# Two low passes of a matmul group moved to the two row halves of the TensorE array

## The chip, the cores and the metric

The kernel runs on one core of one Trainium2 chip. The metric is device time in microseconds, from the start of the program to its end. Each kernel is timed in several runs, and one execution is recorded by the hardware profiler. TensorE (PE in the rows) multiplies matrices, its weight loads (PEld) are listed apart, DVE is VectorE, ACT is ScalarE, POOL is GpSimd, and SP issues every DMA.

## The reference

```
x  = softmax(q @ agents.T * s) @ (softmax(agents @ k.T * s) @ v)     # 12480 tokens, 49 agents, width 128
h  = x @ moe_w_in                                                    # 128 -> 2048
g  = (a0 + a1*h + a2*h^2 + a3*h^3) / (1 + |b0|*|h| + |b1|*h^2 + 1e-6)
x1 = g @ moe_w_out                                                   # 2048 -> 128
r  = max(x1 @ moe2_w_in, 0)
y  = (s2 * r*r + b2) @ moe2_w_out                                    # the output, 12480 x 128
```

## The kernel before, in words

The prologue, some 77 us, computes the agents' attention over all keys, `agent_v`, and folds it into the first layer: `aw = agent_v @ moe_w_in` has 49 rows and 2048 columns, so the first layer of a token is its 49 softmax weights times `aw`. To keep precision with the fast fp32r matmul, `aw` is split into a high part `aw_hi` and the rest `aw_lo`. Both stand twice in a tile of 113 rows, on rows 0 to 48 and on rows 64 to 112 (`LO_ROW` is 64, `STACK` 113). The softmax weights of a tile of 480 tokens are split in the same way and stacked: in `q_att` rows 0 to 48 hold the high parts, rows 64 to 112 the rests. One pass of `q_att` over `aw_hi` thus adds up high times high and rest times high, and one over `aw_lo` the two products with the low weights.

Then come 26 tiles of 480 tokens, each cut into 8 slots (`PAIRS`), 208 slots in all. A slot takes two chunks of 128 hidden columns (c = 0 and 1) through both layers, software-pipelined. `slot()` of each engine writes out its part: slot n computes on PE the hidden values of layer one for slot n (L371 and L372 into the PSUM tile `hid1`, one bank for each chunk, two buffers), the output matmul of layer one for slot n-3 (L383, plain fp32, two matmuls that each run as two passes), layer two's hidden values for slot n-12 (L404, L405, L406, three fp32r passes for each of two chunks) and layer two's output for slot n-14 (L431). In slot 1 of a tile PE also computes the scores of the next tile (L278), and in slot 6 it turns the next tile's split softmax weights (L285); ACT then copies them to `q_att` (L479), two buffers, one for each parity of the tile. ACT and DVE compute the rational function between (L496 to L522, L632 to L658), POOL squares layer two's hidden values (L696).

Every engine works through its own list in the order written, and semaphores carry what waits for what. PE waits in a slot for `w_ready` (DVE has read the `hid1` buffer of two slots before), `g_ready`, `relu_ready` and `sq_ready`, and in a tile's first slot for `q_att_ready`. SP's list holds all transfers in one queue: the loads of the prologue, then for each pair of tiles the load of `q` for tile t+4 (L253) and the store of tile t's output (L257).

Each matmul carries a tile of the array, which follows from the rows and columns of its weights: nearly all use the whole array, 128 rows by 128 columns. In the prologue L327 (49 weight columns) and L338 use 64 columns of it, L314 (one row) 32 rows, and L340 (49 rows) 64 rows.

Of the kernel before, what the change touches and what calls it, by code (L numbers as in the profile page):

```python
# [28 lines left out]
F32 = mybir.dt.float32  # L29
F32R = mybir.dt.float32r  # L30
# [4 lines left out]
N_AG = 49  # L35
TILE = 480
BLK = 120
TILES = N_TOK // TILE
TB = TILE // BLK
CHUNKS = FF // 128  # L40
PAIRS = CHUNKS // 2
# [7 lines left out]
LO_ROW = 64  # L49
STACK = LO_ROW + N_AG  # L50
# [28 lines left out]
def build(nc, qT, kT, v, agT, w_in1, w_out1, a, b, w_in2, w_out2, s2, b2, outT):  # L79
    ctx = ExitStack()  # L80
    with ctx:
        def sb(name, shape, dt=F32):
            return ctx.enter_context(nc.sbuf_tensor(name, shape, dt))

        def sem(name):
            return ctx.enter_context(nc.semaphore(name))
# [30 lines left out]
        aw_hi = sb("aw_hi", [STACK, FF], F32R)  # L117
        aw_lo = sb("aw_lo", [STACK, FF], F32R)
# [15 lines left out]
        q_wgt = sb("q_wgt", [BLK, TB, N_AG])  # L134
        q_split = sb("q_split", [BLK, TB, STACK])
        q_att = sb("q_att", [STACK, 2, TILE], F32R)
        x1 = sb("x1", [D, TILE])
        x1_hi = sb("x1_hi", [D, 2, TILE], F32R)
        x1_lo = sb("x1_lo", [D, 2, TILE], F32R)
# [2 lines left out]
        hid1 = ctx.enter_context(nc.psum_tensor("hid1", [128, 2, 2, BANK], F32))  # L142
# [16 lines left out]
        win1_landed, wout1_landed = sem("win1_landed"), sem("wout1_landed")  # L159
        win2_landed, wout2_landed = sem("win2_landed"), sem("wout2_landed")  # L160
        y_stored = [sem(f"y_stored{i}") for i in range(2)]

        consts_ready = sem("consts_ready")
        ident_zero = sem("ident_zero")
# [16 lines left out]
        qlo_ready, q_turned, q_att_ready = sem("qlo_ready"), sem("q_turned"), sem("q_att_ready")  # L181

        h1_ready, y_ready, u_ready = sem("h1_ready"), sem("y_ready"), sem("u_ready")
# [26 lines left out]
        def runs(first, lag):  # L210

            return lag <= first < SLOTS + lag
# [5 lines left out]
        @block.sync  # L218
        def _(sp):
            def load_v(c):  # L220
                if c >= V_RING:
                    sp.wait_ge(v_used, c - V_RING + 1)
                sp.dma_start(v_ring[:, c % V_RING, :], v[:, c * VC * D:(c + 1) * VC * D]).then_inc(v_landed[c % V_RING], 16)

            sp.dma_start(k_ring[:, 0, 0:TILE], kT[:, 0:TILE]).then_inc(k_first_landed, 16)
            sp.wait_ge(ag_zero, 1)
            sp.dma_start(ag_two[:, 0, 0:N_AG], agT).then_inc(ag_landed, 16)
            sp.dma_start(ag_two[:, 1, LO_ROW:STACK], agT).then_inc(ag_landed, 16)
            for c in range(KCHUNKS):
                if c >= K_RING:  # L230
                    sp.wait_ge(kscore_ready, c - K_RING + 1)
                skip = TILE if c == 0 else 0
                sp.dma_start(k_ring[:, c % K_RING, skip:], kT[:, c * KC * BLK + skip:(c + 1) * KC * BLK]).then_inc(k_landed[c % K_RING], 16)
                if c % 2 == 0 and c > KCHUNKS - 2 * V_RING:
                    load_v((c - KCHUNKS) // 2 + V_RING)
                if c == KCHUNKS - 1:
                    sp.dma_start(q_sb[:, 0, :], qT[:, 0:TILE]).then_inc(q_landed[0], 16)
                if c == 1:
                    sp.dma_start(coef_row[0:1, 0:4], a).then_inc(coef_landed, 16)
                    sp.dma_start(coef_row[0:1, 4:6], b).then_inc(coef_landed, 16)  # L240
                    sp.dma_start(coef_row[0:1, 6:7], s2).then_inc(coef_landed, 16)
                    sp.dma_start(coef_row[0:1, 7:8], b2).then_inc(coef_landed, 16)
            sp.dma_start(w_in1_sb[:], w_in1).then_inc(win1_landed, 16)
            for c in range(V_RING, VCHUNKS):
                load_v(c)
            sp.dma_start(q_sb[:, 1, :], qT[:, TILE:2 * TILE]).then_inc(q_landed[1], 16)
            sp.dma_start(wout1_sb[:], w_out1.rearrange("(c p) d -> p c d", p=128)).then_inc(wout1_landed, 16)
            sp.dma_start(w_in2_sb[:], w_in2).then_inc(win2_landed, 16)
            sp.dma_start(wout2_sb[:], w_out2.rearrange("(c p) d -> p c d", p=128)).then_inc(wout2_landed, 16)

            def load_q(t, buf):
                sp.wait_ge(qs_ready, t - 1)
                sp.dma_start(q_sb[:, buf, :], qT[:, bass.ds(t * TILE, TILE)]).then_inc(q_landed[buf], 16)  # L253

            def store_y(t, buf):
                sp.wait_ge(y_out_ready, t + 1)
                sp.dma_start(outT[:, bass.ds(t * TILE, TILE)], y_out[:, buf, :]).then_inc(y_stored[buf], 16)  # L257

            load_q(2, 0)
            load_q(3, 1)  # L260
            with sp.Fori(0, (TILES - 4) // 2) as i:
                for k in range(2):
                    load_q(i * 2 + (4 + k), k)
                    store_y(i * 2 + k, k)
            for t in range(TILES - 4, TILES):
                store_y(t, t % 2)
            for k in range(2):
                sp.wait_ge(y_stored[k], 16 * (TILES // 2))

# [2 lines left out]
        def _(pe):  # L272
# [49 lines left out]
            for c in range(VCHUNKS):  # L322
                pe.wait_ge(v_landed[c % V_RING], 16 * (c // V_RING + 1))
                pe.wait_ge(kexp_ready, c + 1)
                for j in range(VC):
                    blk = c * VC + j
                    mm = nc.tensor.matmul(acc1[0:N_AG, 0:D], scores[:, blk, :], v_ring[:, c % V_RING, j * D:(j + 1) * D],  # L327
                                          start=(blk == 0), stop=(blk == KBLKS - 1))
# [16 lines left out]
            for c in range(4):  # L345
                nc.tensor.matmul(aw_banks[c], avT[:], w_in1_sb[:, c * BANK:(c + 1) * BANK],
                                 start=True, stop=True).then_inc(aw_ready, 1)

            def slot(at, at2, tile, first, j):
                p, parity = j % PAIRS, j // PAIRS  # L350
                next_tile = first // PAIRS + 1 < TILES
                if p == Q_SCORE_SLOT and next_tile:
                    if first > LAG_HID2:
                        pe.wait_ge(relu_ready, at(-LAG_HID2))
                    buf = 1 - parity
# [4 lines left out]
                if runs(first, 0):  # L360

                    if p == 0:
                        pe.wait_ge(q_att_ready, tile(0, 1))
                    if first >= 2:
                        pe.wait_ge(w_ready, at(-1))
                    if first < PAIRS:
                        pe.wait_ge(aw_lo_ready, p // 2 + 1)
                    for c in range(2):
                        h = hid1[:, j % 2, c, 0:TILE]
                        cols = slice((2 * p + c) * 128, (2 * p + c + 1) * 128)  # L370
                        nc.tensor.matmul(h, aw_hi[:, cols], q_att[:, parity, :], start=True, stop=False)  # L371
                        mm = nc.tensor.matmul(h, aw_lo[:, cols], q_att[:, parity, :], start=False, stop=True)  # L372
                    mm.then_inc(h1_ready, 1)
                if runs(first, LAG_OUT1):
                    po = (j - LAG_OUT1) % PAIRS
# [6 lines left out]
                    for c in range(2):  # L382
                        mm = nc.tensor.matmul(acc1[:, 0:TILE], wout1_sb[:, 2 * po + c, :], ubuf[:, (j - LAG_OUT1) % U_BUFS, c, :],  # L383
                                              start=(po == 0 and c == 0), stop=(po == PAIRS - 1 and c == 1))
                    mm.then_inc(out1_done, 1)
                if COLSUM_SLOT <= first < LAG_HID2:
# [4 lines left out]
                    for c in range((first - COLSUM_SLOT) * share, (first - COLSUM_SLOT + 1) * share):  # L391
                        mm = nc.tensor.matmul(acc2[:, 0:1], wout2_sb[:, c, :], ones[:, 0:1], start=(c == 0), stop=(c == CHUNKS - 1))
# [30 lines left out]
                if runs(first, LAG_OUT2):  # L423
# [6 lines left out]
                    for c in range(2):  # L430
                        mm = nc.tensor.matmul(acc2[:, 0:TILE], wout2_sb[:, 2 * po + c, :], rbuf[:, (j - LAG_OUT2) % R_BUFS, c, :],  # L431
                                              start=(po == 0 and c == 0), stop=(po == PAIRS - 1 and c == 1))
# [4 lines left out]
                if runs(first, LAG_HID2) and scored:  # L437
                    pe.wait_ge(qdif_ready, tile(0, 2))
                    hidden2(0)

            run_slots(pe, slot)


# [289 lines left out]
```

## Time and profile before

| | us |
|---|---|
| median of three runs | 1270.52 (1270.04 to 1279.21) |
| profiled execution, device time | 1272.88 |
| its span | 1271.1 |
| PE busy | 1235.8 of the span (97%) |
| PE weight loads busy | 786.6 (62%) |
| ACT busy | 1081.0 (85%) |
| DVE busy | 1028.3 (81%) |
| POOL busy | 481.5 (38%) |

Busy time of PE is modelled: matmuls are pipelined, and a record can begin before the array takes up the first column. What a pass costs in a stream is read from the distance between starts.

### The profile page before, as it was taken

The numbers are of one execution on the slowest core, as the hardware profiler recorded it, in microseconds if no ns is written. First come the engines' busy times: TensorE is split into PE (matmuls) and PEld (weight loads), VectorE is DVE, ScalarE is ACT, GpSimd is POOL, SyncE is SP. The second block draws the span as 40 slices with busy tenths as digits, with TensorE's granted clock in tenths as the row PEclk, the third lists the DMA queues.
The fourth block names the chain that finished last, engine by engine and source line by source line (L and its number), as shares of the span: only waits on it lengthen the run. The fifth ranks groups of instructions, "written<-read, shape, count | busy, mean of one in ns | idle before, by whom it ended". The sixth has DMA issues, their size and how long they took to land.

```text
span 1271.1 us, 14182 instructions
## 1 busy us (share of the span) xinstructions
PE 1235.8 (97%) x4415; PEld 786.6 (62%) x4415; DVE 1028.3 (81%) x1027; ACT 1081.0 (85%) x1212; POOL 481.5 (38%) x298
## 2 busy tenths in 40 slices
PE   7877899999999999999999999999999999999998
PEld 3754566666666666666666666666666666666665
DVE  1659988888888888888888888888888888888860
ACT  3357998999899899989989998998999899899973
POOL 0001243444344344434424433442443344244345
PEclk9888999999999999999999999999999999999999
DMA  8750000000000000000000000000000000000000
GB/s 242 182 144 8 0 1 16 16 15 0 15 15 0 15 15 15 0 15 15 0 15 15 15 0 15 15 0 15 15 15 0 15 15 0 15 8 9 1 9 15
DMA packets 12242, 30.04 MB, mean 24 GB/s; under 512 B 1536, under 2 KB 8448, under 8 KB 11968
## 3 DMA queue, kind: packets, MB, share of 16 engines
q1 hardware_dynamic: 12224, 29.81, 8.2%
q8 instruction: 10, 0.16, 0.1%
q14 instruction: 8, 0.07, 0.0%
HBM read 23.41 MB, written 6.39 MB: 23 GB/s over the span
## 4 chain that ended last, share of the span: by engine, by line
PE 92%; DVE 4%; DMA 2%; issue 1%; ACT 0%; SPq 0%; DVEq 0%; ACTq 0%
PE acc L431 26%; PE acc L383 25%; PE hid L404 7%; PE hid L406 7%; PE hid L405 7%; PE hid L371 7%; PE hid L372 7%; PE acc L327 2%; PE hid L278 2%; DMA work<-kT 2%; DVE work L658 1%; DVE work L632 1%; DVE work L644 1%; PE hid L285 1%; PE acc L307 1%
## 5 line engine op out<-in xcount | busy, mean ns | idle before, releaser
L696 POOL TENSOR_TENSOR work<-work 128x960 f32<-128x960 f32 x208 | 371.7, 1787 | 558.4 <-DVE work L658 545.5
L383 PE MATMUL acc<-work,wout_sb 128*128 128x480 f32 x832 | 373.6, 571 | 13.0 <-DVE work L658 12.2
L431 PE MATMUL acc<-work,wout_sb 128*128 128x480 f32 x832 | 368.4, 565 | 0.7 <-DVE bias L653 0.7
L632 DVE TENSOR_TENSOR work<-work,hid 128x960 f32<-128x960 f32 x208 | 239.6, 1152 | 95.0 <-ACT work L500 93.3
L658 DVE SCALAR_TENSOR_TENSOR work<-work,coef 128x960 f32<-128x960 f32 x208 | 257.3, 1237 | 51.2 <-ACT work L522 51.2
L519 ACT ACTIVATE work<-hid 128x960 f32<-128x960 f32 x208 | 207.5, 998 | 84.9 <-PE hid L406 84.9
L514 ACT ACTIVATE work<-work,c_den,coef_den 128x960 f32<-128x960 f32 x208 | 252.1, 1212 | 7.7 <-DVE work L644 7.7
L637 DVE SCALAR_TENSOR_TENSOR work<-work,coef,hid 128x960 f32<-128x960 f32 x208 | 252.4, 1214 | 6.5
L644 DVE SCALAR_TENSOR_TENSOR work<-work,coef_den 128x960 f32<-128x960 f32 x208 | 254.0, 1221 | 0.0
L404 PE MATMUL hid<-x_hi,win_hi 128*128 128x480 f32 x416 | 246.4, 592 | 0.0
L500 ACT ACTIVATE work<-hid,coef 128x960 f32<-128x960 f32 x208 | 246.1, 1183 | 0.0
L496 ACT ACTIVATE work<-hid 128x960 f32<-128x960 f32 x208 | 207.0, 995 | 33.4 <-PE hid L372 33.4
L383 PEld LDWEIGHTS acc<-work,wout_sb 128*128 128x128 f32 x832 | 157.4, 190 | 120.9 <-issue 91.9
L431 PEld LDWEIGHTS acc<-work,wout_sb 128*128 128x128 f32 x832 | 157.0, 189 | 102.8 <-issue 90.0
L371 PE MATMUL hid<-q_att,aw_hi 113*128 113x480 f32 x416 | 209.9, 505 | 5.5 <-DVE work L637 5.3
L522 ACT ACTIVATE work<-work 128x960 f32<-128x960 f32 x208 | 214.8, 1033 | 0.3
L372 PE MATMUL hid<-q_att,aw_lo 113*128 113x480 f32 x416 | 158.8, 382 | 0.0
L405 PE MATMUL hid<-x_lo,win_hi 128*128 128x480 f32 x416 | 157.6, 379 | 0.0
L406 PE MATMUL hid<-x_hi,win_lo 128*128 128x480 f32 x416 | 157.6, 379 | 0.0
L404 PEld LDWEIGHTS hid<-x_hi,win_hi 128*128 128x128 f32 x416 | 78.4, 188 | 54.5 <-issue 48.0
L405 PEld LDWEIGHTS hid<-x_lo,win_hi 128*128 128x128 f32 x416 | 78.7, 189 | 53.4 <-issue 48.6
L371 PEld LDWEIGHTS hid<-q_att,aw_hi 113*128 113x128 f32 x416 | 79.3, 191 | 41.4 <-issue 26.6
(80 smaller groups left out, 647.3 us busy)
## 6 DMA issues: line engine op xcount, KB each, us to landing
work<-v SPq DMA_DIRECT2D x8, 780.0 KB, 8.7
q_sb<-qT SPq DMA_DIRECT2D x26, 240.0 KB, 2.6
outT<-y_out SPq DMA_DIRECT2D x26, 240.0 KB, 2.0
work<-kT SPq DMA_DIRECT2D x12, 480.0 KB, 7.2
w_in_sb<-w_in SPq DMA_DIRECT2D x2, 1024.0 KB, 15.6
work<-kT SPq DMA_DIRECT2D x2, 240.0 KB, 3.0
ag_two<-agT SPq DMA_DIRECT2D x2, 24.5 KB, 2.5
wout_sb<-w_out SPq DMA_DIRECT2D x2, 0.5 KB, 10.6
```

The costliest lines, as they stand in the source:

```text
L371: nc.tensor.matmul(h, aw_hi[:, cols], q_att[:, parity, :], start=True, stop=False)
L372: mm = nc.tensor.matmul(h, aw_lo[:, cols], q_att[:, parity, :], start=False, stop=True)
L383: mm = nc.tensor.matmul(acc1[:, 0:TILE], wout1_sb[:, 2 * po + c, :], ubuf[:, (j - LAG_OUT1) % U_BUFS, c, :], start=(po == 0 and c == 0), s ...
L404: nc.tensor.matmul(h, win2_hi[:, cols], x_hi, start=True, stop=False)
L405: nc.tensor.matmul(h, win2_hi[:, cols], x_lo, start=False, stop=False)
L431: mm = nc.tensor.matmul(acc2[:, 0:TILE], wout2_sb[:, 2 * po + c, :], rbuf[:, (j - LAG_OUT2) % R_BUFS, c, :], start=(po == 0 and c == 0), s ...
L514: nc.scalar.activation(q, q, ACT.Ln, scale=B1_SAFE, bias=c_den[:, 0:1]).then_inc(ln_ready, 1)
L632: nc.vector.tensor_tensor(u, u, h, ALU.mult).then_inc(v_ready, 1)
L637: nc.vector.scalar_tensor_tensor(out=u, in0=u, scalar=A1, in1=h, op0=ALU.add, op1=ALU.mult).then_inc(w_ready, 1)
L644: nc.vector.scalar_tensor_tensor(out=q, in0=y, scalar=B_RATIO, in1=y, op0=ALU.add, op1=ALU.mult).then_inc(den1_ready, 1)
L658: nc.vector.scalar_tensor_tensor(out=u, in0=u, scalar=A0, in1=q, op0=ALU.add, op1=ALU.mult).then_inc(g_ready, 1)
L696: nc.gpsimd.tensor_tensor(r, r, r, ALU.mult).then_inc(sq_ready, 1)
```

## The change

The two passes over `aw_lo` of a slot are rewritten. Before, each chunk had a pass over `aw_hi` and one over `aw_lo`, both with all 113 rows of `q_att`. Now the two `aw_hi` passes come first, unchanged, and then two passes over `aw_lo` that take only the 49 rows of high softmax weights: chunk 0 uses rows 0 to 48 of `aw_lo` and of `q_att`, chunk 1 rows 64 to 112 of `aw_lo` and a new tile `q_hi_low`, which holds a second copy of the high weights on those rows. The product of the rests with the low weights is no longer computed. These two matmuls carry tiles of 64 rows by 128 columns, at rows 0 and 64.

The copy is a transfer that SP issues for each tile, 49 rows of 480 values from `q_att` to `q_hi_low`, two buffers. It waits for `q_att_ready`, and from the third tile on for the layer-one matmuls of the tile that used the buffer before. PE waits for it (`q_hi_landed`) at the head of a tile's first slot.

```diff
+        q_hi_low = sb("q_hi_low", [STACK, 2, TILE], F32R)
...
+            def copy_q_hi(t, buf, first=False):
+                sp.wait_ge(q_att_ready, t + 1)
+                if not first:
+                    sp.wait_ge(h1_ready, t * PAIRS - PAIRS)
+                sp.dma_start(q_hi_low[LO_ROW:STACK, buf, :].bitcast(F32), q_att[0:N_AG, buf, :].bitcast(F32)).then_inc(q_hi_landed[buf], 16)
+
+            copy_q_hi(0, 0, True)
             load_q(2, 0)
+            copy_q_hi(1, 1, True)
             load_q(3, 1)
+            copy_q_hi(2, 0)
             with sp.Fori(0, (TILES - 4) // 2) as i:
                 for k in range(2):
                     load_q(i * 2 + (4 + k), k)
                     store_y(i * 2 + k, k)
+                    copy_q_hi(i * 2 + (3 + k), 1 - k)
             for t in range(TILES - 4, TILES):
                 store_y(t, t % 2)
+                if t == TILES - 4:
+                    copy_q_hi(TILES - 1, (TILES - 1) % 2)
...
                     if p == 0:
                         pe.wait_ge(q_att_ready, tile(0, 1))
+                        pe.wait_ge(q_hi_landed[parity], tile(0, 0) * 8 + (16 if parity == 0 else 8))
...
                     for c in range(2):
-                        h = hid1[:, j % 2, c, 0:TILE]
                         cols = slice((2 * p + c) * 128, (2 * p + c + 1) * 128)
-                        nc.tensor.matmul(h, aw_hi[:, cols], q_att[:, parity, :], start=True, stop=False)
-                        mm = nc.tensor.matmul(h, aw_lo[:, cols], q_att[:, parity, :], start=False, stop=True)
+                        nc.tensor.matmul(hid1[:, j % 2, c, 0:TILE], aw_hi[:, cols], q_att[:, parity, :], start=True, stop=False)
+                    for c, q_hi in enumerate((q_att[0:N_AG, parity, :], q_hi_low[LO_ROW:STACK, parity, :])):
+                        cols = slice((2 * p + c) * 128, (2 * p + c + 1) * 128)
+                        rows = slice(c * LO_ROW, c * LO_ROW + N_AG)
+                        mm = nc.tensor.matmul(hid1[:, j % 2, c, 0:TILE], aw_lo[rows, cols], q_hi, start=False, stop=True)
                     mm.then_inc(h1_ready, 1)
```

PE's list from slot 15 on, before: the layer-one passes of a slot and the output matmul behind them.

```order
L371 MATMUL hid1<-q_att,aw_hi 128x480 [waits w_ready]
L372 MATMUL hid1<-q_att,aw_lo 128x480
L371 MATMUL hid1<-q_att,aw_hi 128x480
L372 MATMUL hid1<-q_att,aw_lo 128x480
L383 MATMUL acc1<-work,wout1_sb 128x480 [waits g_ready]
L383 MATMUL acc1<-work,wout1_sb 128x480
```

The same place in the changed kernel (L385 is the `aw_hi` pass, L389 the `aw_lo` pass, L400 the output matmul).

```order
L385 MATMUL hid1<-q_att,aw_hi 128x480 [waits w_ready]
L385 MATMUL hid1<-q_att,aw_hi 128x480
L389 MATMUL hid1<-q_att,aw_lo 128x480
L389 MATMUL hid1<-q_hi_low,aw_lo 128x480
L400 MATMUL acc1<-work,wout1_sb 128x480 [waits g_ready]
L400 MATMUL acc1<-work,wout1_sb 128x480
```

The number of passes is the same; the two over `aw_lo` now stand side by side, between passes that use the whole array.

SP's list of the changed kernel, from the last weight load to the end of the first tile of the loop.

```order
L251 DMA wout_sb<-w_out 128x16x128
L265 DMA q_hi_low<-q_att 49x480 [waits q_att_ready]
L255 DMA q_sb<-qT 128x480 [waits qs_ready]
L265 DMA q_hi_low<-q_att 49x480 [waits q_att_ready]
L255 DMA q_sb<-qT 128x480 [waits qs_ready]
L265 DMA q_hi_low<-q_att 49x480 [waits h1_ready,q_att_ready]
...
L255 DMA q_sb<-qT 128x480
...
L259 DMA outT<-y_out 128x480
L264 ISA [waits q_att_ready]
L265 DMA q_hi_low<-q_att 49x480 [waits h1_ready]
```

The first copy (L265) stands behind all weight loads of the prologue; the copy for tile t+3 stands behind the store of tile t, and the loads of `q` (L255) now stand behind copies.

## Rows read from the trace of the kernel before

**Rows 1.** Stretch of 200 us (five alike): busy PE, PEld, DVE, ACT, POOL; PEclk, DMA, GB/s.

```profile
600.00:800.00 200.00, 200.00 (x703) 127.11 (x702) 171.47 (x172) 181.01 (x202) 80.49 (x48) 1.00 0.03 10
```

**Rows 2.** Chain that ended last, shares of the span by engine.

```profile
PE 92%; DVE 4%; DMA 2%; issue 1%; ACT 0%; SPq 0%; DVEq 0%; ACTq 0%
```

**Rows 3.** Timeline of PE, slot 14's wait: start us, length us, engine, line, shapes.

```profile
149.06 1.85 PE L431 MATMUL acc<-work,wout_sb 128*128 128x480 f32 x4 [0.65 <-DVE bias L653]
```

**Rows 4.** Timeline of PE and its weight loads, layer one of a slot.

```profile
703.56 0.38 PE L371 MATMUL hid<-q_att,aw_hi 113*128 113x480 f32 x1
703.78 0.38 PE L372 MATMUL hid<-q_att,aw_lo 113*128 113x480 f32 x1
703.78 0.41 PEld L383 LDWEIGHTS acc<-work,wout_sb 128*128 128x128 f32 x2
704.00 1.77 PE L383 MATMUL acc<-work,wout_sb 128*128 128x480 f32 x4
...
709.40 1.77 PE L383 MATMUL acc<-work,wout_sb 128*128 128x480 f32 x4
```

**Rows 5.** Timeline of PEld, three weight loads back to back.

```profile
105.18 0.41 PEld L392 LDWEIGHTS acc<-ones,wout_sb 128*128 128x128 f32 x3 [0.21 <-issue]
```

**Rows 6.** Timeline of the prologue: a turn without L314 (whole array), a turn with it.

```profile
13.55 0.97 PE L310 MATMUL acc<-work,ag_two 128*113 128x480 f32 x2
14.36 0.55 PE L293 MATMUL hid<-ident,work 113*120 113x113 f32 x4
14.74 0.97 PE L307 MATMUL acc<-work,ag_two 128*113 128x480 f32 x2
15.55 0.97 PE L310 MATMUL acc<-work,ag_two 128*113 128x480 f32 x2
16.45 0.29 PEld L314 LDWEIGHTS hid<-coef_row,ones 1*128 1x128 f32 x2 [0.72 <-issue]
16.76 0.39 PEld L293 LDWEIGHTS hid<-ident,work 113*120 113x120 f32 x4
17.20 0.57 PE L307 MATMUL acc<-work,ag_two 128*113 128x480 f32 x1
```

**Rows 7.** Timeline of the prologue: L285 (whole array) between L327 (64 columns).

```profile
51.59 11.55 PE L327 MATMUL acc<-work,scores 120*49 120x128 f32 x104
...
62.66 0.49 PE L327 MATMUL acc<-work,scores 120*49 120x128 f32 x3
63.07 0.48 PEld L285 LDWEIGHTS hid<-ident,q_split 120*113 120x113 f32 x4 [0.18 <-issue]
63.67 0.28 PEld L327 LDWEIGHTS acc<-work,scores 120*49 120x49 f32 x3
```

**Rows 8.** Timeline of PE, slots: L285 between passes of the whole array.

```profile
681.06 1.77 PE L383 MATMUL acc<-work,wout_sb 128*128 128x480 f32 x4
682.67 0.57 PE L285 MATMUL hid<-ident,q_split 120*113 120x120 f32 x4
...
683.31 0.38 PE L405 MATMUL hid<-x_lo,win_hi 128*128 128x480 f32 x1
```

**Rows 9.** Timeline of SP and PE: the last prologue load, and layer one's first pass.

```profile
69.73 0.71 SPq L249 DMA_DIRECT2D wout_sb<-w_out  x1
...
76.79 0.78 PE L371 MATMUL hid<-q_att,aw_hi 113*128 113x480 f32 x1
```

**Rows 10.** Busy time and transfers in a stretch of 1 us (columns as Rows 1).

```profile
77.00:78.00 1.00, 1.00 (x5) 0.72 (x4) 0.69 (x1) 0.73 (x2) 0.00 (x0) 1.00 1.03 297
```

**Rows 11.** DMA issues: number, KB each, median us to landing.

```profile
q_sb<-qT SPq DMA_DIRECT2D x26, 240.0 KB, 2.6
```

**Rows 12.** Timeline, one tile: output on ACT, softmax weights on ACT, next tile's first pass.

```profile
680.59 0.83 ACT L535 ACTIVATE y_out<-acc,bias,coef 128x480 f32<-128x480 f32 x1
...
683.28 0.57 ACT L479 ACTIVATE q_att<-hid 113x480 fp32r<-113x480 f32 x1
...
691.04 0.76 PE L371 MATMUL hid<-q_att,aw_hi 113*128 113x480 f32 x1
```

More of the change, by code:

```diff
@@ L161, in build @@
         y_stored = [sem(f"y_stored{i}") for i in range(2)]
+        q_hi_landed = [sem(f"q_hi_landed{i}") for i in range(2)]
         consts_ready = sem("consts_ready")
```

## The prediction, on record before the changed kernel ran

> **What bounds the kernel now.** I read the busy shares by stretch first. From 200 us to 1200 us PE is busy all of the time at a granted clock of 1.00, while ACT, the next engine, has 181 of 200 us and DVE 171 [rows 1]. The chain that ended last runs through PE for 92% of the span [rows 2]. Going through PE's timeline, the last place where it waits for another engine is slot 14, whose L431 stood 0.65 us for DVE [rows 3]; L431 first runs in slot 14, so slots 15 to 207, 193 of them, follow without a wait, and a slot lasts as long as its PE passes: 704.00 to 709.40 is 5.40 us from one L383 to the next [rows 4]. What the change takes or gives per slot on PE therefore goes into the time 193 times. The 15 slots before wait for DVE and ACT.
>
> **What it removes.** In a stream an fp32r pass over 480 columns starts 0.22 us after the one before (703.56, 703.78, 704.00), and the weights of a pass are loaded while the one before runs: L383's loads start at 703.78, with the L372 ahead of it [rows 4]. The four layer-one passes cost 4 x 0.22 = 0.88 us a slot. If the two `aw_lo` passes ran at the same time and nothing else changed, one pass would go: 0.22 us, 42 us in 193 slots. The rest-times-low product that is left out costs nothing and saves nothing by itself, since a pass over 49 rows streams the same 480 columns.
>
> **What it adds on PE.** The two `aw_lo` passes work on 64-row tiles, the passes before and behind on the whole array. So each slot switches the shape of the tile twice. The prologue shows what that costs. In an ordinary turn two L310 passes take 13.55 to 14.36, 0.81 us, and L293 follows without a gap. In the turn with L314, a tile of 32 rows, L310 starts at 15.55 and would be through at 16.36, but L314's weights are loaded only at 16.45: 0.09 us later, and not ahead of time [rows 6]. The pass cannot start before its weights are in; loads of 128 columns follow each other every (0.41 - 0.19) / 2 = 0.11 us [rows 5]. So the way in costs 0.09 + 0.11 = 0.20 us. On the way out L314's two loads end at 16.45 + 2 x 0.11 = 16.67 and L293's begin at 16.76, again 0.09 us behind; from there to L307 it takes 0.44 us, against 0.38 in the ordinary turn (14.36 to 14.74), so 0.06 more [rows 6]. The way out costs 0.15 here, and 0.20 if the whole load is exposed.
>
> The other switch of the prologue agrees. L327 uses 64 columns of the array; its passes start every 0.11 us (104 in 11.55), so the last of the three ahead of L285 starts at 62.88 and is through at 62.99, and L285's loads start at 63.07, 0.08 behind [rows 7]. From there to L327's next load is 0.60 us. The same four L285 passes between whole-array passes take 682.67 to 683.09 (a pass of 0.22 before 683.31), 0.42 us, and start on the spot: 681.06 and four passes of 0.403 give 682.67 [rows 8]. There L285 waits for the same POOL result, so the gap in the prologue is not the wait's. A load and a stop thus cost 0.60 - 0.42 = 0.18 us. I take 0.20 for the way in and 0.18 for the way out: L383's weights are 128 columns like L314's, and its first pass has nothing to catch up with.
>
> Inside the pair, the second half's weights follow the first half's by 0.11 us [rows 5], and I let its pass start by so much later, the first one's running beside it. No row shows two passes at once, so this is bounded from both sides: 0.00 if both start together, 0.22 if the array takes them one after another.
>
> The sum of a slot: hi passes 0.44, way in 0.20, offset 0.11, stream 0.22, way out 0.18, together 1.15 us against 0.88: **+0.27 us**. With the lower ends (offset 0, way out 0.15) it is 0.44 + 0.20 + 0.22 + 0.15 = 1.01, +0.13; with the upper (offset 0.22, way out 0.20) 1.28, +0.40. Times 193: +52.1 us, between +25 and +77.
>
> No row shows a tile of 64 rows entered in a stream. The Trainium skill, "TensorEngine Tiling (Array Packing)", Key Properties, says of any change of the tiling mode that it drains TensorE, which speaks against this change; that the trace's 32-row and 64-column switches cost alike agrees with it, and 64 rows next to 128 no run shows yet.
>
> **What it adds elsewhere.** The copy of a tile is issued by SP behind the store of the tile three before, whose output ends at 681.42, and waits for `q_att`, ready at 683.85; PE asks for it at 691.04 [rows 12]. That leaves 7.2 us. A load of 240 KB takes 2.6 us from issue to landing [rows 11], and the copy has 49 x 480 x 4 bytes, 94 KB; SP needs 0.7 us for an issue [rows 9]. Hidden; without that cover it would cost about 2.6 us a tile. The loads of `q` that now stand behind copies are issued over a tile before they are used, and cost nothing.
>
> The first copy is different. SP has issued the last weight load by 70.44, with the transfers still running at full share until 78 [rows 9, 10], and the first slot starts at 76.79 [rows 9]. The queue is one, so the copy lands behind that load: not before 70.44 + 2.6 = 73.0, which would cost nothing, and at the latest some 94 / 240 x 2.6 = 1.0 us behind the traffic's end, at about 79, which costs 2.2 us. I take 1.5, since the load of `q` that now follows it was part of that traffic. A gain is excluded: it is an added wait.
>
> Slots 0 to 14 have PE waiting in most of them, 0.65 us in the one shown [rows 3]; between 0 and 15 x 0.27 = 4 us, I take 1.
>
> **The sum.** 52.1 + 1.5 + 1 = 54.6 us on the profiled execution's 1272.9, 1327.5. That execution is 2.4 above the median of the runs, so the forecast is **1325 us**. Its own ends: 1270.5 + 25 = 1296 and 1270.5 + 77 + 4 + 2.2 = 1354.
>
> **The rivals.**
> - *Faster: the switch to row halves does not stop the array.* The low pair's weights would be loaded under the second hi pass, as L372's are now, and a slot would lose 0.22 us: 193 x 0.22 = 42, plus 1.5 for the first copy, 1230 us. It decides where both switches together cost under 0.11 us with the offset, or 0.22 without. For it: no row shows 64-row tiles in a stream, and other shapes need not speak for them. Against: both kinds of switch in the prologue stopped the stream, in and out [rows 6, 7]. 10%.
> - *Both halves start together.* Offset 0.00: a slot is 1.04, +0.16, 193 x 0.16 = 31, with the 2.5 of the small terms (1.5 and 1) 1304 us. For it: the two loads go to different rows. Against: back-to-back loads anywhere in the trace keep their 0.11 us [rows 5]. 20%. The Trainium skill, "TensorE: Matmul & The Clock Gate", Part 3 (The mechanism), has passes on different row groups start about 4 ns apart; by that rule this rival's sum holds, and no run here shows it yet.
> - *The halves don't overlap.* Offset 0.22: +0.38, 193 x 0.38 = 73, 1346 us. For it: each pass reads its own 480 columns and adds them into its own bank, which nothing here shows done twice at a time. Against: the rows are disjoint. 15%.
> - *Only one of the two switches costs*: 0.27 - 0.19 = +0.08, 15 + 2.5, 1288 us. Against: the way out of L314 stopped as the way in did. 7%.
> - *The change doesn't do what it says*: the passes run as whole-array passes one after another, 1272 us with the first copy. Against: the matmuls carry their tiles. 4%.
>
> The forecast keeps 44%. The range that holds four of five cases goes from 1288, where one switch costs, to 1356, the upper end of the forecast and of the passes in turn; the faster rival lies outside. About 1% (13 us) is what a measurement of this kernel tells from no change: faster 0.10, same 0.04, slower 0.86.
>
> **What would show it.** In the changed profile: a slot of 5.67 us from one output matmul of layer one to the next, instead of 5.40; the weight loads of the first `aw_lo` pass starting about 0.31 us after the second hi pass starts (0.22 and 0.09), those of the output matmul about as long after the second `aw_lo` pass; starts of the two halves 0.11 us apart, or 0.00, or 0.22, which picks among the rivals; no wait for the copy except before the first slot. The forecast is wrong if the low pair's loads start together with the second hi pass, or if PE's granted clock falls below 1.00 between 200 and 1200 us, which I give no price.

## The result, and the profile after

The changed kernel takes 1310.84 us (median of four runs, 1306.61 to 1312.81) against 1273.81 for the kernel before in the same comparison: the ratio of their runs is 1.0285, with a 95% interval from 1.0244 to 1.0327. The forecast was 1325, in a range from 1288 to 1356, on a kernel before at 1270.5. The direction and the cause held; the slot's price was +0.17 us where +0.27 was forecast.

The page of the changed kernel, first the busy times, then the clock, then the chain that ended last by engine.

```profile
PE 1274.6 (97%) x4415; PEld 735.7 (56%) x4415; DVE 1029.1 (78%) x1027; ACT 1091.0 (83%) x1212; POOL 481.2 (37%) x298
...
PEclk9878999999999999999999999999999999999999
...
PE 93%; DVE 3%; DMA 2%; issue 1%; ACT 1%; SPq 0%; DVEq 0%; ACTq 0%
```

PE is still the bound, at a granted clock that reads as before from the fifth of the 40 slices on. A stretch of 200 us shows it beside [rows 1] (columns as there):

```profile
600.00:800.00 200.00, 200.00 (x680) 114.38 (x679) 168.16 (x167) 179.32 (x198) 81.86 (x49) 1.00 0.04 13
```

PE is busy throughout and gets fewer passes done in it, 680 where 703 stood [rows 1]. PE's busy time is modelled and does not show the stops; the count of passes does. ACT, DVE and PEld are all less busy: none of them became the limit.

One slot of the changed kernel, to lay beside [rows 4]. Timeline of PE and of its loads: start us, length us, engine, line, shapes.

```profile
1247.47 0.97 PE L385 MATMUL hid<-q_att,aw_hi 113*128 113x480 f32 x2
1247.85 0.19 PEld L385 LDWEIGHTS hid<-q_att,aw_hi 113*128 113x128 f32 x1 [0.21 <-issue]
1248.37 0.18 PEld L389 LDWEIGHTS hid<-q_att,aw_lo 49*128 49x128 f32 x1 [0.34 <-issue]
1248.38 0.48 PE L389 MATMUL hid<-q_att,aw_lo 49*128 49x480 f32 x1
1248.38 0.18 PEld L389 LDWEIGHTS hid<-q_hi_low,aw_lo 49*128 49x128 f32 x1
1248.38 0.48 PE L389 MATMUL hid<-q_hi_low,aw_lo 49*128 49x480 f32 x1
1248.78 0.30 PEld L400 LDWEIGHTS acc<-work,wout_sb 128*128 128x128 f32 x2 [0.23 <-issue]
...
1254.36 1.88 PE L400 MATMUL acc<-work,wout_sb 128*128 128x480 f32 x4
```

The load of the second hi pass starts at 1247.85, as the first begins to stream; with 0.22 us a pass the second streams from 1248.07 to 1248.29. The low pair's loads come at 1248.37, 0.08 us behind that end and not under it. Both loads start together, and both passes. The next whole-array load follows 0.41 us later: 0.11 for the load, 0.22 for one stream, 0.08 for the stop. From L400's start here, 1248.79, to the next one is 5.57 us, against 5.40.

Where the 40 us between the two profiled spans (1271.1 and 1311.3) went is read from three marks. First the ends of the steady stretch: slot 15's and slot 207's output matmul of layer one, in the kernel before,

```profile
152.27 1.77 PE L383 MATMUL acc<-work,wout_sb 128*128 128x480 f32 x4
...
1220.04 1.77 PE L383 MATMUL acc<-work,wout_sb 128*128 128x480 f32 x4
```

and in the changed kernel.

```profile
159.41 1.07 PE L400 MATMUL acc<-work,wout_sb 128*128 128x480 f32 x2
...
1259.93 1.88 PE L400 MATMUL acc<-work,wout_sb 128*128 128x480 f32 x4
```

192 slots take 1067.77 us before and 1100.52 after: 5.561 and 5.732 on average, **+0.171 us a slot, 32.8 us in all**. Behind slot 207 the rest of the two kernels is alike within 0.3 us. Ahead of slot 15 the changed kernel is 7.1 us late, and the timeline of its first slot tells most of it, beside [rows 9].

```profile
76.27 1.97 PE L360 MATMUL hid<-w_in_sb,avT 128*113 128x512 f32 x4 [0.42 <-DVE avT L631]
78.07 1.88 PE L360 MATMUL acc<-w_in_sb,avT 128*113 128x512 f32 x4
81.77 0.67 PE L385 MATMUL hid<-q_att,aw_hi 113*128 113x480 f32 x2 [1.81 <-issue]
```

In the kernel before the first L346, the same matmul, starts at 73.67:

```profile
73.67 1.97 PE L346 MATMUL hid<-w_in_sb,avT 128*113 128x512 f32 x4 [0.42 <-DVE avT L614]
75.47 1.88 PE L346 MATMUL acc<-w_in_sb,avT 128*113 128x512 f32 x4
```

So 2.6 us were lost before the change can act; this point lies anywhere from 71.0 to 83.0 us in the profiles of the experiments below, and is scatter of the prologue. From the last of these matmuls to the first slot it is 1.32 us before (75.47 to 76.79) and 3.70 after (78.07 to 81.77): 2.4 us of waiting for the first copy. The remaining 2.1 us arise in slots 0 to 14. The clock differs there too: from the first pass to slot 15's output matmul (columns as [rows 1], first the kernel before, then the changed one) its mean is 0.86 before and 0.78 after, a mix of its two levels, 1.2 and 2.4 GHz.

```profile
76.79:152.27 75.48, 56.34 (x192) 34.81 (x191) 72.85 (x73) 64.78 (x69) 15.38 (x8) 0.86 0.05 13
81.77:159.41 77.64, 62.32 (x191) 33.67 (x191) 71.63 (x71) 64.22 (x67) 15.39 (x8) 0.78 0.03 7
```

How much of the 2.1 us is the switches' and how much the clock's was not separated. Without the scatter the change costs 32.8 + 2.4 + 2.1 + 0.3 = 37.6 us in this pair of profiles, and 37.0 by the medians.

### The profile page after: what moved, and what is told of

Its sections match the earlier page's. It is cut to its first block, busy times and chain, and to the rows that moved or that the text cites. A ratio compares the mean times of both kernels' runs of the same rounds, so it can differ in the third digit from the quotient of the medians.

```text
span 1311.3 us, 14254 instructions
## 1 busy us (share of the span) xinstructions
PE 1274.6 (97%) x4415; PEld 735.7 (56%) x4415; DVE 1029.1 (78%) x1027; ACT 1091.0 (83%) x1212; POOL 481.2 (37%) x298
## 4 chain that ended last, share of the span: by engine, by line
PE 93%; DVE 3%; DMA 2%; issue 1%; ACT 1%; SPq 0%; DVEq 0%; ACTq 0%
PE acc L400 28%; PE acc L448 26%; PE hid L421 7%; PE hid L422 7%; PE hid L423 7%; PE hid L385 7%; PE hid L389 6%; PE acc L341 2%; DMA work<-kT 2%; PE hid L292 2%; DVE work L675 1%; DVE work L661 1%; DVE work L649 1%; PE hid L299 1%; PE acc L321 1%
## 5 line engine op out<-in xcount | busy, mean ns | idle before, releaser
L400 PE MATMUL acc<-work,wout_sb 128*128 128x480 f32 x832 | 397.0, 600 | 10.8 <-DVE work L675 10.7
L448 PE MATMUL acc<-work,wout_sb 128*128 128x480 f32 x832 | 368.3, 565 | 0.6 <-DVE bias L670 0.6
L536 ACT ACTIVATE work<-hid 128x960 f32<-128x960 f32 x208 | 204.9, 985 | 91.5 <-PE hid L423 89.6
L513 ACT ACTIVATE work<-hid 128x960 f32<-128x960 f32 x208 | 203.4, 978 | 50.2 <-PE hid L389 50.2
L517 ACT ACTIVATE work<-hid,coef 128x960 f32<-128x960 f32 x208 | 242.1, 1164 | 0.0
L400 PEld LDWEIGHTS acc<-work,wout_sb 128*128 128x128 f32 x832 | 143.3, 192 | 150.7 <-issue 136.9
L448 PEld LDWEIGHTS acc<-work,wout_sb 128*128 128x128 f32 x832 | 156.8, 189 | 102.8 <-issue 90.1
L539 ACT ACTIVATE work<-work 128x960 f32<-128x960 f32 x208 | 211.8, 1018 | 0.3
L385 PE MATMUL hid<-q_att,aw_hi 113*128 113x480 f32 x416 | 177.5, 508 | 5.7 <-DVE work L654 3.8
L385 PEld LDWEIGHTS hid<-q_att,aw_hi 113*128 113x128 f32 x416 | 77.8, 194 | 64.1 <-issue 55.6
L694 POOL TENSOR_TENSOR q_wgt<-q_wgt,q_rsum 120x196 f32<-120x196 f32 x26 | 35.2, 1353 | 182.8 <-DVE q_rsum L606 182.8
```

The source lines that it names most:

```text
L385: nc.tensor.matmul(hid1[:, j % 2, c, 0:TILE], aw_hi[:, cols], q_att[:, parity, :], start=True, stop=False)
```

## The experiments

Two theories were tested. **The switch theory**: each change of the shape of the array's tile costs a stop and a load that nothing covers, about 0.2 us together, and the two halves run fully side by side. **Its rivals**: the narrow passes themselves cost more, or overlap only in the records; or the order of the passes and the copies' traffic cost the time. All diffs are against the changed kernel.

**No switch.** The low passes use the whole array again; order, copies and waits stay.

```diff
-                    for c, q_hi in enumerate((q_att[0:N_AG, parity, :], q_hi_low[LO_ROW:STACK, parity, :])):
+                    for c in range(2):
                         cols = slice((2 * p + c) * 128, (2 * p + c + 1) * 128)
-                        rows = slice(c * LO_ROW, c * LO_ROW + N_AG)
-                        mm = nc.tensor.matmul(hid1[:, j % 2, c, 0:TILE], aw_lo[rows, cols], q_hi, start=False, stop=True)
+                        mm = nc.tensor.matmul(hid1[:, j % 2, c, 0:TILE], aw_lo[:, cols], q_att[:, parity, :], start=False, stop=True)
```

> The two low passes use the whole array again (113 rows of q_att over aw_lo), in the changed order hi, hi, lo, lo; the copies and PE's wait for them stay. Theory (each switch of the tile shape costs a stop of 0.10 us and an uncovered weight load of 0.11 us): no switch is left, a slot is back at 5.40 us, and only the wait for the first copy stays, about 2.4 us: before + 2.4, near 1276 us. Rival (the new order of the passes, or the copies' traffic, costs the time): it stays near the changed kernel's 1311 us, a slot near 5.57.

Measured: 1277.34 us against 1273.92, ratio 1.0032 (1.0007 to 1.0057). Timeline of its PE in an ordinary slot, with the loads of the low passes:

```profile
1218.68 1.77 PE L399 MATMUL acc<-work,wout_sb 128*128 128x480 f32 x4
...
1223.43 0.40 PEld L388 LDWEIGHTS hid<-q_att,aw_lo 113*128 113x128 f32 x2
...
1223.64 0.59 PE L388 MATMUL hid<-q_att,aw_lo 113*128 113x480 f32 x2
...
1224.08 1.77 PE L399 MATMUL acc<-work,wout_sb 128*128 128x480 f32 x4
```

A slot is 5.40 us, the loads run ahead of their passes again, and what is left over the kernel before is 3.4 us. The first slot waited as in the changed kernel: its profile has 3.67 us from the last `aw` matmul (82.84) to the first pass (86.51), 2.4 more than before; the other 1.0 lies inside the interval, which reaches from 0.9 to 7.3 us. The output matmuls of slot 15 and slot 207 stand here:

```profile
161.70 1.77 PE L399 MATMUL acc<-work,wout_sb 128*128 128x480 f32 x4
...
1229.47 1.77 PE L399 MATMUL acc<-work,wout_sb 128*128 128x480 f32 x4
```

They are 1067.77 us apart, just as in the kernel before. The order of the passes, the copies and PE's wait for them cost nothing in these 192 slots; the 64-row tiles are the cause.

**Two switches, no overlap.** Both low passes on rows 0 to 48. The copies are made and waited for, but not read.

```diff
-                    for c, q_hi in enumerate((q_att[0:N_AG, parity, :], q_hi_low[LO_ROW:STACK, parity, :])):
+                    for c in range(2):
...
-                        rows = slice(c * LO_ROW, c * LO_ROW + N_AG)
-                        mm = nc.tensor.matmul(hid1[:, j % 2, c, 0:TILE], aw_lo[rows, cols], q_hi, start=False, stop=True)
+                        mm = nc.tensor.matmul(hid1[:, j % 2, c, 0:TILE], aw_lo[0:N_AG, cols], q_att[0:N_AG, parity, :], start=False, stop=True)
```

> Both low passes use rows 0 to 48, so they keep the 64-row tiles and the two switches, but stand on the same rows. Theory (in the changed kernel the two halves run fully at once): they must now follow each other, the second's weights loaded under the first: one stream more, +0.22 us a slot, 5.79 in an ordinary slot, 193 x 0.22 = 42 us, about 1353 us. Rival 1 (the halves never overlapped, equal starts in the records are an artefact): no change, 1311 us. Rival 2 (a load does not hide under a pass of 64 rows): +0.33, about 1375 us.

Measured: 1354.39 us, ratio 1.065 (1.0595 to 1.0706). Timeline of its PE and loads:

```profile
1283.22 1.88 PE L399 MATMUL acc<-work,wout_sb 128*128 128x480 f32 x4
...
1288.38 0.29 PEld L388 LDWEIGHTS hid<-q_att,aw_lo 49*128 49x128 f32 x2 [0.34 <-issue]
...
1289.00 0.30 PEld L399 LDWEIGHTS acc<-work,wout_sb 128*128 128x128 f32 x2 [0.33 <-issue]
...
1289.00 1.88 PE L399 MATMUL acc<-work,wout_sb 128*128 128x480 f32 x4
```

The slot is 5.78 us, the changed kernel's 5.57 and one stream more. The second load goes under the first pass: from the pair's loads to the next whole-array load it is 0.62 us, 0.11 + 2 x 0.22 + 0.08. So the overlap of the halves in the changed kernel is real and worth a whole stream, and the two switches cost 5.78 - 5.40 = 0.38 us, 0.19 each.

**Four switches, no overlap.** Each chunk's low pass behind its hi pass.

```diff
-                    for c in range(2):
-                        cols = slice((2 * p + c) * 128, (2 * p + c + 1) * 128)
-                        nc.tensor.matmul(hid1[:, j % 2, c, 0:TILE], aw_hi[:, cols], q_att[:, parity, :], start=True, stop=False)
                     for c, q_hi in enumerate((q_att[0:N_AG, parity, :], q_hi_low[LO_ROW:STACK, parity, :])):
                         cols = slice((2 * p + c) * 128, (2 * p + c + 1) * 128)
                         rows = slice(c * LO_ROW, c * LO_ROW + N_AG)
+                        nc.tensor.matmul(hid1[:, j % 2, c, 0:TILE], aw_hi[:, cols], q_att[:, parity, :], start=True, stop=False)
```

> Order hi 0, low 0 (upper half), hi 1, low 1 (lower half): four switches of the tile shape a slot instead of two, and no overlap of the halves. Theory (0.20 us a switch): 0.88 + 4 x 0.20 = 1.68 us for layer one against 0.88 before, a slot of 6.20 us, 193 x 0.80 = 154 us over before, about 1430 us. Rival (the cost is one per slot, or lies in the narrow passes themselves): as with both passes on the same half, about 1353 us.

Measured: 1432.84 us, ratio 1.1225 (1.1156 to 1.1293). Timeline of its loads on PEld, and of the output matmuls that bound the slot:

```profile
1374.60 1.88 PE L398 MATMUL acc<-work,wout_sb 128*128 128x480 f32 x4
...
1379.53 0.18 PEld L387 LDWEIGHTS hid<-q_att,aw_lo 49*128 49x128 f32 x1 [0.52 <-issue]
1379.93 0.19 PEld L386 LDWEIGHTS hid<-q_att,aw_hi 113*128 113x128 f32 x1 [0.22 <-issue]
1380.35 0.18 PEld L387 LDWEIGHTS hid<-q_hi_low,aw_lo 49*128 49x128 f32 x1 [0.22 <-issue]
1380.75 0.30 PEld L398 LDWEIGHTS acc<-work,wout_sb 128*128 128x128 f32 x2 [0.23 <-issue]
1380.75 1.88 PE L398 MATMUL acc<-work,wout_sb 128*128 128x480 f32 x4
```

Load, stream, stop, next load: 0.41 us a pass where it is 0.22 in a stream, in both directions. The slot is 6.15 us, +0.75 over 5.40, 0.19 for each of the four switches. Against the run above, two more switches cost 6.15 - 5.78 = 0.37 us. Over the 192 slots from slot 15 to slot 207 the mean is 6.331 against 5.561, +0.770, again 0.19 a switch. The price is one per switch, not one per slot and not one of the narrow passes.

**All of layer one in halves.** Three pairs of 64-row passes, one way in and one way out; a second copy per tile.

```diff
...
-                    for c in range(2):
-                        cols = slice((2 * p + c) * 128, (2 * p + c + 1) * 128)
-                        nc.tensor.matmul(hid1[:, j % 2, c, 0:TILE], aw_hi[:, cols], q_att[:, parity, :], start=True, stop=False)
-                    for c, q_hi in enumerate((q_att[0:N_AG, parity, :], q_hi_low[LO_ROW:STACK, parity, :])):
...
+                    for w, q_up, q_low in ((aw_hi, q_att, q_hi_low), (aw_hi, q_hi_low, q_att), (aw_lo, q_att, q_hi_low)):
+                        for c, q_half in enumerate((q_up[0:N_AG, parity, :], q_low[LO_ROW:STACK, parity, :])):
...
+                            mm = nc.tensor.matmul(hid1[:, j % 2, c, 0:TILE], w[rows, cols], q_half,
+                                                  start=w is aw_hi and q_up is q_att, stop=w is aw_lo)
```

> All of layer one in halves: three pairs of 64-row passes (high weights over aw_hi, rests over aw_hi, high weights over aw_lo), one way in and one way out a slot; a second copy a tile brings the rests to the rows 0 to 48. Theory (only switches cost, pairs run at once, loads hide under passes of the same tile shape): 0.21 + 3 x 0.22 + 0.20 = 1.07 us against 1.06 in the changed kernel, so 1311 us within 4, a slot of 5.57. Rival (each narrow pair costs more than one stream, by the 0.2 to 0.4 us that the changed kernel's pair lost): two more pairs in place of two whole-array passes make 5.8 to 6.4 us a slot, 1350 us or more.

Measured: 1306.45 us, ratio 1.0247 (1.0205 to 1.0289), which the changed kernel's 1.0285 cannot be told from. The time is 0.6 us below the band that was expected, 1311 within 4. Timeline of its loads:

```profile
1255.82 0.18 PEld L388 LDWEIGHTS hid<-q_att,aw_hi 49*128 49x128 f32 x1 [0.70 <-DVE work L654]
1255.83 0.29 PEld L388 LDWEIGHTS hid<-q_hi_low,aw_hi 49*128 49x128 f32 x2
1255.93 0.19 PEld L388 LDWEIGHTS hid<-q_att,aw_hi 49*128 49x128 f32 x1
1256.15 0.18 PEld L388 LDWEIGHTS hid<-q_att,aw_lo 49*128 49x128 f32 x1
1256.15 0.18 PEld L388 LDWEIGHTS hid<-q_hi_low,aw_lo 49*128 49x128 f32 x1
1256.67 0.30 PEld L400 LDWEIGHTS acc<-work,wout_sb 128*128 128x128 f32 x2 [0.33 <-issue]
```

Only the first pair's loads stand in the open; the second pair's go out 0.11 us later and the third's at 1256.15, 0.22 behind, under the pairs ahead of them. From the first load to the whole-array load it is 0.85 us: 0.11, three streams of 0.22, and 0.08. In one shape of tile the halves stream without a gap; six half passes take the time of three whole ones. The slot of 5.57 us is as expected, since the number of switches and streams is that of the changed kernel. The first slot waits for two copies here, 5.38 us from the last `aw` matmul (81.54) to the first pass (86.92).

**The first copy from another queue, and earlier.** ACT issues it right behind the instruction that writes `q_att`.

```diff
-            copy_q_hi(0, 0, True)
...
             q_take(1, 0)
+            act.wait_ge(q_att_ready, 1)
+            act.dma_start(q_hi_low[LO_ROW:STACK, 0, :].bitcast(F32), q_att[0:N_AG, 0, :].bitcast(F32)).then_inc(q_hi_landed[0], 16)
```

> The changed kernel, with only the first tile's copy issued by ACT right after it has written q_att, instead of by SP behind the last weight load. Theory (in the changed kernel the first slot stood some 2.4 us for that copy, because it is behind the weight loads in SP's list): layer one's first pass starts without that wait, right behind the last aw matmul, and the time falls by about 2.4 us, which a single time cannot tell, so the gap between L360's last pass and L385's first in the profile decides: about 0.4 us in place of 2.6. Rival (the transfers' traffic itself holds the copy, whatever queue it is in): the gap stays above 1.5 us. A slot stays at 5.57 us for both.

Measured once: 1305.51 us, against one 1271.57 of the kernel before beside it; a single pair of runs scatters by more than the effect. The timeline of its PE decides, with the last `aw` matmul and the first pass:

```profile
72.84 1.88 PE L359 MATMUL acc<-w_in_sb,avT 128*113 128x512 f32 x4
74.16 1.00 PE L384 MATMUL hid<-q_att,aw_hi 113*128 113x480 f32 x2
```

1.32 us, as in the kernel before, in place of 3.70: the wait is gone. (The expectation named 0.4 and 2.6 for this distance. The 2.6 is the idle time of the weight loads in the changed kernel, the 0.4 stands in no row; in starts of passes they are 1.32 and 3.70.) ACT issued the copy at 61.74, ahead of SP's last weight load (67.07), where SP had issued it behind that load (73.25 behind 72.49). So the place behind the weight loads held the first copy; whether another queue alone, at the later time, would have helped was not run. No such wait shows in the later tiles: the run without switches makes the same copies and waits, and its 192 slots take the time of the kernel before.

The ordinary slot, by the number of switches, and the mean of the 192 slots from slot 15's output matmul to slot 207's, which takes in the slots with the next tile's scores and turns (in the table's order 152.27 to 1220.04, 161.70 to 1229.47, 159.41 to 1259.93, 164.19 to 1262.25, 153.97 to 1294.80, 165.14 to 1380.75):

| kernel | switches | low passes | slot us | over before | mean us | over before |
|---|---|---|---|---|---|---|
| before | 0 | whole array, in turn | 5.40 | | 5.561 | |
| no switch, new order | 0 | whole array, in turn | 5.40 | 0.00 | 5.561 | 0.000 |
| changed | 2 | halves, together | 5.57 | 0.17 | 5.732 | 0.171 |
| all halves | 2 | halves, together | 5.57 | 0.17 | 5.719 | 0.158 |
| same half | 2 | 64 rows, in turn | 5.78 | 0.38 | 5.942 | 0.381 |
| hi, low, hi, low | 4 | 64 rows, in turn | 6.15 | 0.75 | 6.331 | 0.770 |

0.19 us a switch and -0.22 for the overlap give 0.38 - 0.22 = 0.16 for the changed kernel and for all halves, 0.38 for the same half and 0.76 for four switches.

## Why the prediction was right, and where it was off

- *What bounds it.* Right: PE without a wait from slot 15 on, so that a slot's price counts in full. 192 slots at +0.171 are 32.8 of the 37.
- *The saving, 0.22 us.* Right: taking the overlap away costs 0.21 (5.78 against 5.57).
- *The switches, 0.20 and 0.18.* Right: the forecast's two add up to 0.38, and 0.38 was measured with two, 0.75 to 0.77 with four. The prologue's 32-row and 64-column tiles [rows 6, 7] gave the price of a 64-row tile. The low pair's load came 0.30 us after the second hi pass began (1248.07 to 1248.37), where 0.31 was forecast. The rule of the Trainium skill, "TensorEngine Tiling (Array Packing)", Key Properties, that a change of mode drains the engine, held for 64 rows too: about 0.08 us between the end of the stream and the next load, in all four places of the run with four switches.
- *The second half's offset, 0.11 us.* **This is the step that failed.** It was taken from loads for the same rows [rows 5]; the loads for different row halves start within 0.01 us of each other, and the passes with them. Measured offset: 0.00. That is 0.11 x 193 = 21 us of the forecast's 54.6, more than the whole of its excess over the measured 37.0; the two small terms below, which were forecast too low, and a slot that cost 0.01 us more than the other terms give took part of it back. The slot came out at 5.57 us where 5.67 was to show the forecast. The range holds the time because its ends were drawn with 0.00 and 0.22 for this term, not because the value chosen was right; and 3.3 us of the nearness of 1325 to 1310.84 are the kernel before, 1273.81 here and 1270.52 there. The rival in which both halves start together had +0.16 us a slot and 1304 us, with a chance of 20%; it is what happened, and the other terms make up the rest. The Trainium skill, "TensorE: Matmul & The Clock Gate", Part 3 (The mechanism), which has such passes start about 4 ns apart, agrees with the trace as far as rows to 0.01 us can show it. (The loads of the trace of before do not all keep 0.11 us, as the forecast had it: two of 49 columns at 63.67 take 0.17 us together, 0.12 each, and so start 0.05 apart; those of 128 columns keep it.) The trace of before could not choose between 0.00 and 0.22, and the middle was taken by a row of another kind.
- *The first copy, 1.5 us.* It was 2.4, a little over the forecast's latest, 2.2. The DMA engines' busy share was still 0.99 from 80 to 81 us and 0.34 in the next, and the first pass began at 81.77: the copy came in at the end of that traffic, as the latest case has it, and a value between the cases was taken. It did not land behind the weight load ahead of it, as the forecast had it: that load, issued at 72.49, landed 9.9 us later by the profile, at about 82.4 and so behind the first pass. The forecast also took 0.7 us for an issue of SP; the copy's took 3.62, from 73.25 to 76.87:

```profile
72.49 0.72 SPq L251 DMA_DIRECT2D wout_sb<-w_out  x1
73.25 3.62 SPq L265 DMA_DIRECT2D q_hi_low<-q_att  x1
76.91 1.33 SPq L255 DMA_DIRECT2D q_sb<-qT  x1
```

  In the kernel before, the issue behind the last weight load, which the forecast had at hand, took 5.01:

```profile
70.48 5.01 SPq L253 DMA_DIRECT2D q_sb<-qT  x1
```

  The median of the 26 copies' issues is 0.76. How much of the 2.4 us the long issue makes was not separated. The copies of the later tiles cost nothing, as forecast.
- *Slots 0 to 14, 1 us.* 2.1, inside the bound of 4. The forecast had no term for the clock of these slots, which was 0.86 before and 0.78 after; in the run without switches it was 0.84, and they took 75.19 us (86.51 to 161.70) against 75.48 before.
- *The rivals.* A stream that does not stop was wrong: it would have been 1230 us. Passes one after another were wrong by the same-half run. Only one switch costing was wrong: the way in and the way out show 0.41 us a pass alike.

## What to carry to other kernels

Splitting the array by rows saves one stream for each pair of narrow passes, and pays two switches for each excursion from the whole array: here 0.22 against 0.38 us. By these numbers, as an estimate that no run tests, an excursion needs two pairs to pay (0.44 against 0.38), and only where each pair replaces two whole passes; six half passes for four whole ones, as layer one needs here, save 0.22 and no more. Before such a change, look in the trace for any matmul with fewer rows or columns among whole-array ones, a single one in the prologue will do, and read the distance from the end of the stream to its load. A slot that stays in halves throughout would pay no switch, but the output matmuls of both layers would have to be rewritten for it; that was not tried, and none of the versions run beats the kernel before.

## What the runs showed of the hardware

- Weight loads for different row halves run at the same time (1248.37 and 1248.38, 1256.15 twice), while loads for the same rows follow each other by 0.11 us.
- A load hides under a pass of the same tile shape, whole or half (1223.43, 1256.15), and never under one of another shape: at the switches of the runs the next load comes some 0.08 us behind the end of the stream, worked out with 0.22 us a pass (1248.29 to 1248.37).
- A half pass of 49 rows streams at the whole pass's 0.22 us (1255.93 to 1256.15 from one pair's loads to the next), and two that add into two banks at once do not slow each other: three such pairs take 0.85 us, with 0.11 for the first load and 0.08 for the stop.
